# Layer 1's cosine with an int32 turn count, and all of its high parts on ScalarE

## What was changed

The rounding activation now adds a quarter turn and writes an int32; VectorE subtracts a quarter and t from that integer; the sine has no bias and needs no absolute value, so this activation is gone. All eight high parts of g of a tile of layer 1 are made by ScalarE. Layer 2 is as it was.

```diff
-ROUND = 1.5 * 2.0**23
+QUARTER = 0.25
+TURN = float(np.nextafter(np.float32(TWO_PI), np.float32(0)))
...
-        s1 = Signals(sem, 1, hi_on_act=(6, 7))
+        s1 = Signals(sem, 1, hi_on_act=tuple(range(8)))
...
                 act.wait_ge(s1.h_ready, pairs(i, c + 1))
-                act.activation(phase[:, n, :], slots[n][:],
-                               ACT.Identity, bias=ROUND).then_inc(s1.inner, 1)
-
-            def fold(i, c):
+                act.activation(phase[:, n, :].bitcast(I32), slots[n][:],
+                               ACT.Identity, bias=QUARTER).then_inc(s1.inner, 1)
+
+            def cosine(i, c):
...
                 act.wait_ge(s1.reduced, pairs(i, c + 1))
-                act.activation(phase[:, n, :], phase[:, n, :], ACT.Abs).then_inc(s1.folded, 1)
-
-            def cosine(i, c):
...
-                act.wait_ge(s1.folded, pairs(i, c + 1))
-                act.activation(phase[:, n, :], phase[:, n, :], ACT.Sin,
-                               bias=math.pi / 2, scale=-TWO_PI).then_inc(s1.func, 1)
+                act.activation(phase[:, n, :], phase[:, n, :], ACT.Sin, scale=-TURN).then_inc(s1.func, 1)
...
                 if not is_late(c):
                     round_turns(i, c + LEAD)
-                fold(i, c + 2)
                 g_hi_on_act(act, s1, i, c + 1)
                 cosine(i, c + 2)
...
-                dve.scalar_tensor_tensor(phase[:, n, :], phase[:, n, :], ROUND, slots[n][:],
+                dve.scalar_tensor_tensor(phase[:, n, :], phase[:, n, :].bitcast(I32), QUARTER, slots[n][:],
                                          ALU.subtract, ALU.subtract).then_inc(s1.reduced, 1)
```

More of the change, by code:

```diff
@@ L24 @@
 F32R = mybir.dt.float32r
+I32 = mybir.dt.int32
 ALU = mybir.AluOpType
@@ L64, in __init__ @@
         self.reduced = sem(f"reduced{n}")
-        self.folded = sem(f"folded{n}")
         self.func = sem(f"func{n}")
@@ L493, in fold @@
                 act.wait_ge(s1.reduced, pairs(i, c + 1))
-                act.activation(phase[:, n, :], phase[:, n, :], ACT.Abs).then_inc(s1.folded, 1)
-            def cosine(i, c):
-                if not pair_exists(i, c):
-                    return
-                n = slot1[c % PAIRS]
-                act.wait_ge(s1.folded, pairs(i, c + 1))
-                act.activation(phase[:, n, :], phase[:, n, :], ACT.Sin,
-                               bias=math.pi / 2, scale=-TWO_PI).then_inc(s1.func, 1)
+                act.activation(phase[:, n, :], phase[:, n, :], ACT.Sin, scale=-TURN).then_inc(s1.func, 1)
             def step(i, c):
```

## The program it belongs to

```python
# x: (4, 4096, 192) after a causal 7-tap mix per head group, flattened to 16384 tokens
def _moe_ref(x, w_in, w_out):          # layer 1: w_in (192, 2048), w_out (2048, 192)
    h = x @ w_in
    g = h * np.cos(h)
    return (g @ w_out).astype(np.float32)

def _moe2_ref(x, w_in, w_out):         # layer 2, same shapes
    h = x @ w_in
    g = np.where(h > 0.0, h, np.exp(np.minimum(h, 0.0)) - 1.0)
    return (g @ w_out).astype(np.float32)
```

## The kernel as it stood

| | value |
|---|---|
| time, median of 3 runs | 2664.23 us |
| lowest, highest | 2664.18, 2664.59 us |
| span of the profiled execution | 2661.5 us |
| TensorE busy | 2493.5 us (94%) |
| VectorE busy | 1891.6 us (71%) |
| ScalarE busy | 1597.5 us (60%) |
| GpSimd busy | 1380.7 us (52%) |

### Profiler output for the unedited kernel

How to read it: one execution, slowest core, us unless ns; L and a number is a source line. 1 busy time by engine, 2 the same in 40 slices (tenths; PEclk the granted TensorE clock), 3 DMA queues, 4 the chain that set the end, 5 groups by cost and what they waited for, 6 DMA issues and landing times.

```text
span 2661.5 us, 31420 instructions
## 1 busy us (share of the span) xinstructions
PE 2493.5 (94%) x10752; PEld 1967.3 (74%) x10752; DVE 1891.6 (71%) x1808; ACT 1597.5 (60%) x1739; POOL 1380.7 (52%) x596
## 2 busy tenths in 40 slices
PE   5899989898989898989889999999999999999999
PEld 4666667676767676766668888888888888888887
DVE  8999999999999999999986444444444444444443
ACT  4666676666666666767657555555555555555554
POOL 2454545454445445454676555555555555555554
PEclk9999999999999999999999999999999999999999
DMA  3010000000000000000110000000000000000000
GB/s 87 15 28 16 26 18 24 20 22 26 16 28 14 28 14 28 14 28 14 45 53 29 20 22 28 28 20 22 28 28 20 22 28 26 21 22 28 24 17 13
DMA packets 77431, 66.56 MB, mean 25 GB/s; under 512 B 25170, under 2 KB 62034, under 8 KB 77394
## 3 DMA queue, kind: packets, MB, share of 16 engines
q1 hardware_dynamic: 77393, 66.09, 8.7%
HBM read 40.90 MB, written 25.17 MB: 25 GB/s over the span
## 4 chain that ended last, share of the span: by engine, by line
PE 51%; DVE 28%; issue 15%; POOL 3%; ACT 2%; DVEq 1%; DMA 0%; POOLq 0%; ACTq 0%; SPq 0%
PE acc_a L268 14%; DVE mixed L546 13%; PE acc_b L274 10%; DVE g L603 6%; PE slot L249 5%; PE slot L253 5%; PE slot L251 5%; PE slot L250 5%; PE slot L252 5%; DVE phase L592 4%; POOL g_lo L356 3%; DVE xb L309 2%; DVE g_hi L344 1%; PE slot L786 1%; ACT x_t L458 1%
## 5 line engine op out<-in xcount | busy, mean ns | idle before, releaser
L356 POOL TENSOR_TENSOR g_lo<-g,g_hi 128x1024 fp32r<-128x1024 f32 x512 | 1259.4, 2460 | 1250.9 <-DVE g_hi L344 973.3
L847 DVE SCALAR_TENSOR_TENSOR g<-phase,slot 128x1024 f32<-128x1024 f32 x256 | 312.5, 1221 | 673.1 <-ACT phase L821 655.0
L819 ACT ACTIVATE phase<-slot 128x1024 f32<-128x1024 f32 x256 | 263.4, 1029 | 508.2 <-PE slot L253 508.2
L249 PE MATMUL slot<-xa_hi,in_a_hi 128*128 128x512 f32 x1024 | 418.3, 408 | 92.3 <-DVE g L603 86.1
L546 DVE SCALAR_TENSOR_TENSOR mixed<-x_t,taps,mixed 128x512 f32<-128x512 f32 x384 | 503.4, 1333 | 0.0
L485 ACT ACTIVATE phase<-slot 128x1024 f32<-128x1024 f32 x256 | 263.4, 1029 | 353.8 <-PE slot L253 352.0
L250 PE MATMUL slot<-xa_lo,in_a_hi 128*128 128x512 f32 x1024 | 401.6, 392 | 0.0
L251 PE MATMUL slot<-xa_hi,in_a_lo 128*128 128x512 f32 x1024 | 401.4, 392 | 0.0
L252 PE MATMUL slot<-xb,in_b_hi 128*128 128x512 f32 x1024 | 401.0, 392 | 0.0
L253 PE MATMUL slot<-xb,in_b_lo 128*128 128x512 f32 x1024 | 400.8, 391 | 0.0
L344 DVE CAST g_hi<-g 128x1024 fp32r<-128x1024 f32 x448 | 351.0, 784 | 15.4
(11 more groups left out here) (71 smaller groups left out, 2496.3 us busy)
## 6 DMA issues: line engine op xcount, KB each, us to landing
x_raw<-in_x SPq DMA_DIRECT2D x32, 384.0 KB, 3.5
out<-out_t SPq DMA_DIRECT2D x32, 384.0 KB, 2.6
mid<-y_a SPq DMA_DIRECT2D x32, 256.0 KB, 2.0
x_raw<-mid SPq DMA_DIRECT2D x32, 256.0 KB, 2.8
x_raw<-mid SPq DMA_DIRECT2D x64, 128.0 KB, 2.8
x_raw<-in_x SPq DMA_DIRECT2D x32, 128.0 KB, 3.2
mid<-y_b SPq DMA_DIRECT2D x32, 128.0 KB, 2.3
stage<-in_moe_w_out SPq DMA_DIRECT2D x4, 512.0 KB, 4.2
```

The costliest lines, as they stand in the source:

```text
L249: pe.matmul(dst, lhsT=layer.in_a_hi[:, f], rhs=xa_hi[:, b, :], start=True, stop=False)
L356: pool.tensor_tensor(g_lo[:, c % G_BUFS, :], g[:, c % 2, :], g_hi[:, c % G_BUFS, :].bitcast(F32), ALU.subtract).then_inc(s.g_lo_ready, 1)
```

## Forecast, written ahead of the run

VectorE sets layer 1's pace; TensorE's idle time caps the gain at 129 us, and the chain g, copy, low part, mixing withholds most. The rest, 0.9 us a tile or 29 us, gives 2635 us, range 2570 to 2680.

## Timing with the edit

Run time went down by 1.8%.

| | before | after |
|---|---|---|
| time, median | 2664.41 us | 2614.95 us (2614.74 to 2615.28) |
| ratio, 95% interval | | 0.9815 [0.9801, 0.9829] |
| span of the profiled execution | 2661.5 us | 2613.0 us |
| steady tile of layer 1 | 43.5 us | 42.2 us |
| layer 2, first to last g | 1213.1 us | 1213.1 us |

The change makes the kernel 49.5 us faster; all of it is in layer 1.

The account below looks back on a forecast made before the run.

Parts of the forecast that it names:

- most of TensorE's idle time (129 us in all) would stay: Layer 1 mixing steps: the chain g, copy, low part, mixing keeps the period, so most of the possible 129 us won't come.
- an estimated 0.9 us a tile: Layer 1, last mixing step and steps without mixing: VectorE reaches g earlier, low part comes sooner, 29 us in all.
- The step that failed: Layer 1: ScalarE loses eight absolute values, gains six copies of about the same length, and is not the limit.
- the sum: Layer 1 estimate: 0.9 us a tile, 29 us in all, giving 2635 us.
- its whole 29 us: Layer 1: the forecast's total gain, at 0.9 us a tile.
- The int32 forms: Layer 1: operations writing or reading int32 were taken to cost what the float ones do.
- The rival: Layer 1: ScalarE's copy waits behind a later rounding, low parts start later; 0.6 us a tile more, 2683 us; slower 0.22.

## Review

### Why the prediction came true, and what it missed

The measured time, 2615 us, lies in the stated range of 2570 to 2680, and the way is right; the central 2635 was 20 us too high. The main cause of the gain of 49.5 us is that VectorE, busy for 96% of the steady stretch before, loses six casts a tile, and that ScalarE, which takes them over, loses its absolute value in the steps where it would otherwise become the limit. Moving the copies alone brought 11 us (2654.3 us beside 2665.2), dropping the absolute value alone brought 3 us (2661.9), and together they bring 49.5. In a steady tile the moved copies alone brought 0.1 to 0.2 us, both halves 1.2. With the copies moved and the absolute value kept, ScalarE works for 7.7 us without a gap around the g of pair 3, and VectorE's g waits 98.7 us in a stretch of 700 for the sine; without the absolute value it waits 49.6.

- The forecast said that most of TensorE's idle time (129 us in all) would stay, because mixing on VectorE is held while GpSimd subtracts. That was right and is shown. The period of the mixing steps stayed, 5.92 us against 5.99. With GpSimd's subtraction at half its width two mixing operations took 1.96 us instead of 3.07, the period fell to 4.81 us, and the kernel took 2482.5 us. The Trainium skill, SBUF — State Buffer, "Who interferes with whom", states that a VectorE instruction with two SBUF inputs contends with a GpSimd instruction that reads SBUF. The Trainium skill, SBUF — State Buffer, "SBUF: two separate sides", adds that whichever starts first has the shared ports for its whole instruction and the other is blocked. The traces agree: mixing that starts within the subtraction ends 1.2 us after it in both widths.
- The forecast put the gain in the last mixing step and in the steps without mixing, until TensorE limits, at an estimated 0.9 us a tile. For TensorE this is what came: its idle time fell from 4.1 to 3.2 us a tile, and before the g of pairs 2 to 4 it fell by 0.96 us. For VectorE it holds only in part. To the g of pair 2, behind the last held mixing, it takes 3.27 us instead of 4.97, since mixing now runs ahead of GpSimd there; but pairs 3, 4 and 5 take 14.88 us together instead of 13.13, and pair 6 takes 1.04 us less. This gain at pair 6 the forecast did not have.
- The step that failed is that ScalarE is not the limit. It was argued from the count over a whole tile, eight absolute values less and six copies more. Around pairs 3 to 6 ScalarE also has the high parts of the input and the transposed input, beside the copies of g. One more ScalarE operation for each of these four pairs took 38 us of the gain back (2653.3 us); the same for the other four pairs took 2 us (2617.1 us). So the absolute value, to which the sum gave nothing, decides whether the freed VectorE time is worth 11 or 49.5 us. By the forecast's own reasoning the moved copies alone would have brought its whole 29 us, where they brought 11.
- The int32 forms cost what the float ones do, as assumed: 1028 ns against 1029 for the rounding on ScalarE, and 1210 against 1213 for the subtraction on VectorE.
- The size: against the 0.9 us a tile of the forecast, a steady tile gained 1.23 us: 0.87 us of TensorE's idle time, and 0.36 us by which TensorE's busy time in the profile is shorter, which the sum did not have. About 14 us more came in the first tile and the last three, which the sum treated as any other. There VectorE also makes low parts of weights or GpSimd splits the weights of layer 2. So 29 us were forecast and 49.5 came, and that the steady part comes so near is partly luck, since the sum had no term for ScalarE.
- The rival was that the copy on ScalarE stands behind the rounding of a later pair, that low parts come later and that they block more mixing. It is real, though moving the copies does not make the kernel slower. With the absolute value kept, the copy of pair 5 starts 3.37 us after its g and holds two mixing operations to 3.56 us, against 1.58 and 2.43 without it. The interval to the g of pair 6 is then 7.54 us instead of 6.40, which is the whole difference between the tiles of the two kernels, 43.3 and 42.2 us. What part of it that hold is worth, and what part TensorE's longer wait for the low part of an earlier pair (9.2 us in 700 against 0.3), stays open. When VectorE got its six copies a tile back, unread, the tile took 45.5 us, 2.0 us more than before the change. Later low parts would explain this, but it was not taken apart. The rival's own time, 2683 us, lay 3 us outside the stated range.

### What to carry to other kernels

When work moves from the busiest engine to a second one, look at the second engine's load in the very steps where it arrives, not at its share over the tile: here an operation of 1.05 us for each pair cost 38 us with four of the eight pairs and 2 us with the others. If VectorE operations with two SBUF inputs are far longer in some places than in others, see whether GpSimd runs at that moment; then the time of GpSimd's operation is the price, and shortening VectorE's own work beside it brings little: in the mixing steps that GpSimd rules the change gave 0.07 to 0.09 us of 6. Two small changes tried one at a time, worth 3 and 11 us, may be worth 49 together. Where one engine runs ahead of another, read a gain from the idle time of the engine that limits, and not only from the intervals of the one that was changed.

### What the runs showed of the hardware that was not expected

- The held mixing shifts with the schedule: after the change the two single-input multiplications that start the mixing take 3.12 us where they took 0.88 (GpSimd's subtraction now lies beside them), and the 64x512 subtraction for the input's low part takes 0.69 us where it took 1.88.
- With an unread copy added in VectorE's loop, VectorE stood up to 4.7 us about once every four tiles, six times in all, without a wait that the profile shows, and the instruction queue's packets rose from 15 to 45. A wait for its own instructions would explain both, but this was not tried, nor whether the length of the loop's code did it. The kernel before, which has casts in the same places, shows no such time on VectorE.
